# Three or five sets between fills instead of four in a fused attention and expert kernel

### Which function is being tuned?

```python
w = exp(weight_gen - max); w = w / (sum(w) + 1e-9)          # over the 7 taps
x = einsum('bshk,bskhg->bshg', w, windows of x)             # 16384 tokens x 192
h = x @ w_in                                                # 16384 x 2048
g = h * clip(h + 3, 0, 6) / 6
out = g @ w_out                                             # 16384 x 192
```

### What does the change do?

For all halves but the first, a table gives the order of the sets. Ten of the sixteen stretches of a half go from four sets to three (five stretches) or five (five stretches); with the two fives of before, one of which moves, a half has then five stretches of three sets, three of four, seven of five and the last of two. The number of sets of a half, the matmuls and the two fills are the same. A part of a tile stays with the kind of stretch, after the first or after the second fill, that it needs, because that decides which half of the rows it runs on. The groups of a tile are no longer side by side everywhere.

```diff
@@ -99,8 +99,31 @@
             (7, 1): both(12, 0)}[d, second_fill]
 
 
-def parts_after(d, second_fill):
-
+SETS_AFTER = {
+    (2, 0): ((0, 0, 0), (1, 0, 0), (0, 0, 1), (1, 0, 1)),
+    (2, 1): ((0, 1, 0), (0, 1, 1), (1, 1, 0), (1, 1, 1)),
+    (3, 0): ((2, 0, 0), (2, 0, 1), (3, 0, 0)),
+    (3, 1): ((2, 1, 0), (2, 1, 1), (3, 1, 0), (3, 0, 1), (4, 0, 0)),
+    (4, 0): ((3, 1, 1), (4, 1, 0), (4, 0, 1)),
+    (4, 1): ((4, 1, 1), (5, 0, 0), (5, 0, 1), (6, 0, 0), (6, 0, 1)),
+    (5, 0): ((5, 1, 0), (5, 1, 1), (6, 1, 0), (6, 1, 1), (7, 0, 0)),
+    (5, 1): ((7, 1, 0), (7, 0, 1), (8, 0, 0)),
+    (6, 0): ((7, 1, 1), (8, 1, 0), (8, 0, 1)),
+    (6, 1): ((8, 1, 1), (9, 0, 0), (9, 0, 1), (10, 0, 0), (10, 0, 1)),
+    (7, 0): ((9, 1, 0), (9, 1, 1), (10, 1, 0), (10, 1, 1), (11, 0, 0)),
+    (7, 1): ((11, 1, 0), (11, 0, 1), (12, 0, 0)),
+    (8, 0): ((11, 1, 1), (12, 1, 0), (12, 0, 1), (13, 0, 0)),
+    (8, 1): ((12, 1, 1), (13, 1, 0), (13, 0, 1), (14, 0, 0), (14, 0, 1)),
+    (9, 0): ((13, 1, 1), (14, 1, 0), (14, 1, 1), (15, 0, 0), (15, 0, 1)),
+    (9, 1): ((15, 1, 0), (15, 1, 1)),
+}
+
+
+def parts_after(q, d, second_fill):
+
+    if not in_first_round(q) or d >= FIRST_DUO + HALF_DUOS:
+        halves, place = divmod(d - FIRST_DUO, HALF_DUOS)
+        return [(TILES * halves + j, part, group) for j, part, group in SETS_AFTER[FIRST_DUO + place, second_fill]]
     h = d % HALF_DUOS
     before, recent, new = 2 * d - 4, 2 * d - 3, 2 * d - 2
     if second_fill:
@@ -760,9 +783,9 @@
         bank_free(q, 2 * d - 3, last)
         fill_first(q, d, last)
         starts = d % HALF_DUOS == FIRST_DUO
-        multiply(q, parts_after(d, 0), 1, None if starts else turns_before(q, d, 0))
+        multiply(q, parts_after(q, d, 0), 1, None if starts else turns_before(q, d, 0))
         fill_second(q, d, last)
-        multiply(q, parts_after(d, 1), 0, turns_before(q, d, 1))
+        multiply(q, parts_after(q, d, 1), 0, turns_before(q, d, 1))
 
     def first_fill(d):
 
@@ -795,7 +818,7 @@
     bank_free(0, 1)
     fill_first(0, FIRST_DUO)
     fill_second(0, FIRST_DUO)
-    multiply(0, parts_after(FIRST_DUO, 1), 0, 2)
+    multiply(0, parts_after(0, FIRST_DUO, 1), 0, 2)
 
     for d in range(FIRST_DUO + 1, FIRST_DUO + 1 + DUOS):
         for g in range(1, GROUPS):
@@ -807,7 +830,7 @@
             bank_free(0, 2 * d - 3)
             pe.wait_ge(s.attn_ready, attended(0, 1))
             transpose_half(0)
-            multiply(0, parts_after(d, 0), 1, turns_before(0, d, 0) - TRANSPOSE_PARTS)
+            multiply(0, parts_after(0, d, 0), 1, turns_before(0, d, 0) - TRANSPOSE_PARTS)
             transpose_half(1)
             multiply(0, both(2 * d - 3, 1), 0, turns_before(0, d, 1) - TRANSPOSE_PARTS)
         if d in (TRANSPOSE_DUO, TRANSPOSE_DUO + 1):
```

### What does the profiler show before the change?

How to read it: one execution, slowest core, us unless ns; L and a number is a source line. 1 busy time by engine, 2 the same in 40 slices (tenths; PEclk the granted TensorE clock), 3 DMA queues, 4 the chain that set the end, 5 groups by cost and what they waited for, 6 DMA issues and landing times.

```text
span 1149.2 us, 33881 instructions
## 1 busy us (share of the span) xinstructions
PE 1129.2 (98%) x13504; PEld 1114.5 (97%) x13504; DVE 786.9 (68%) x1419; ACT 665.2 (58%) x1273; POOL 784.3 (68%) x530
## 2 busy tenths in 40 slices
PE   7899999999999999999999999999999999999997
PEld 5799999999999999999999999999999999999997
DVE  7877766677767677666776767667676676666664
ACT  3555655656656556555655656556566556565554
POOL 5995987678675787757777576786757877576000
PEclk9999999999999999999999999999999999999999
DMA  9013031311303122031311213112031310211100
GB/s 239 10 43 99 28 82 31 97 41 41 81 16 97 41 78 60 22 75 41 97 41 41 70 27 97 41 55 74 22 83 41 89 49 26 63 41 41 43 15 15
DMA packets 57833, 65.97 MB, mean 57 GB/s; under 512 B 8399, under 2 KB 50895, under 8 KB 55883
## 3 DMA queue, kind: packets, MB, share of 16 engines
q1 hardware_dynamic: 57803, 65.55, 21.9%
HBM read 41.14 MB, written 24.38 MB: 57 GB/s over the span
## 4 chain that ended last, share of the span: by engine, by line
PE 95%; POOL 2%; DVE 2%; DMA 0%; ACT 0%; issue 0%; SPq 0%; DVEq 0%; POOLq 0%; ACTq 0%
PE sums L749 47%; PE work L719 15%; PE work L730 14%; PE work L731 9%; PE work L720 8%; PE sums L752 2%; POOL pool_prod L261 1%; POOL pool_acc L263 1%; DVE stage L644 1%; DMA x_first<-x_dram 0%; DVE g_lo L561 0%; POOL pool_acc L254 0%; DVE w_out L626 0%; DVE work L556 0%; ACT g_hi L460 0%
## 5 line engine op out<-in xcount | busy, mean ns | idle before, releaser
L749 PE MATMUL sums<-w_out,g_hi 64*128 64x384 f32 x4096 | 684.8, 351 | 3.7 <-DVE g_lo L561 3.3
L752 PE MATMUL sums<-w_out,g_lo 64*128 64x192 f32 x4096 | 635.8, 247 | 1.2 <-issue 1.2
L749 PEld LDWEIGHTS sums<-w_out,g_hi 64*128 64x128 f32 x4096 | 593.8, 184 | 8.5 <-DVE g_lo L561 4.8
L752 PEld LDWEIGHTS sums<-w_out,g_lo 64*128 64x128 f32 x4096 | 591.7, 187 | 0.0
L556 DVE SCALAR_TENSOR_TENSOR work<-relu,work 128x512 f32<-128x512 f32 x512 | 331.2, 692 | 300.3 <-ACT relu L455 299.5
L455 ACT ACTIVATE relu<-work 128x512 f32<-128x512 f32 x512 | 279.5, 601 | 314.8 <-PE work L731 311.3
L460 ACT CAST g_hi<-work 128x512 fp32r<-128x512 f32 x512 | 300.7, 587 | 82.3 <-DVE work L556 79.6
L561 DVE TENSOR_TENSOR g_lo<-work,g_hi 128x512 fp32r<-128x512 f32 x512 | 330.2, 687 | 14.1
L263 POOL TENSOR_TENSOR pool_acc<-pool_acc,pool_prod 128x768 f32<-128x768 f32 x155 | 288.3, 1860 | 0.0
L261 POOL TENSOR_TENSOR pool_prod<-x_in,w_soft 128x768 f32<-128x768 f32 x150 | 233.7, 1558 | 0.2
L719 PE MATMUL work<-xt_a,w_in 64*128 64x512 f32 x762 | 221.8, 397 | 3.4 <-DVE g_lo L561 2.3
(11 more groups left out here) (61 smaller groups left out, 1001.4 us busy)
## 6 DMA issues: line engine op xcount, KB each, us to landing
x_in<-x_dram SPq DMA_DIRECT2D x60, 336.0 KB, 5.7
turned_dram<-stage SPq DMA_DIRECT2D x30, 384.0 KB, 2.3
out_dram<-x_first SPq DMA_DIRECT2D x120, 96.0 KB, 1.8
stage<-turned_dram SPq DMA_DIRECT2D x120, 64.0 KB, 2.0
stage<-turned_dram SPq DMA_DIRECT2D x120, 32.0 KB, 1.8
w_raw<-weight_gen_dram SPq DMA_DIRECT2D x60, 56.0 KB, 5.9
w_out_raw<-moe_w_out_dram SPq DMA_DIRECT2D x1, 1152.0 KB, 14.4
x_first<-x_dram SPq DMA_DIRECT2D x2, 384.0 KB, 6.0
```

The costliest lines, as they stand in the source:

```text
L749: nc.tensor.matmul(t.sums[n][:, 0:2 * D], t.g_hi[rows, m % G_SLOTS, n * P:(n + 1) * P], t.w_out[rows, j, :], start=(j == 0 and part == 0), ...
L752: ins = nc.tensor.matmul(t.sums[n][:, D:2 * D], t.g_lo[rows, m % G_SLOTS, n * P:(n + 1) * P], t.w_out[rows, j, 0:D], start=False, stop=las ...
```

### What were the times without the change?

| what | before |
|---|---|
| median of the runs | 1151.33 us |
| profiled execution, its own time | 1150.99 us |
| its span | 1149.2 us |
| TensorE matmuls (PE) | 1129.2 us, 98% |
| TensorE weight loads (PEld) | 1114.5 us, 97% |
| VectorE (DVE) | 786.9 us, 68% |
| ScalarE (ACT) | 665.2 us, 58% |
| GpSimd (POOL) | 784.3 us, 68% |
| granted TensorE clock, mean share of full speed | 0.999 |
| chain that ended last: share on PE | 95% |
| one `gate` / one `g_lo` on VectorE | 692 / 687 ns |
| one `relu` / one `g_hi` on ScalarE | 601 / 587 ns |

### What happened to the run time?

The kernel needs nearly the same time, 0.20% more.

With the change the kernel takes 1153.74 us (median of 18 runs, 1152.16 to 1155.49), against 1151.55 us before (18 runs, 1149.53 to 1154.01). The ratio is 1.0020, with a 95% interval of 1.0013 to 1.0027: slower by 0.13 to 0.27%, some 2.2 us.

The account below looks back on a forecast made before the run. TensorE, busy 98% of the span, was taken to set the time. A three plus a five saves 0.005 us against two fours, 0.8 us over 155 pairs, giving 1150.5 us, range 1146.8 to 1153.0.

Parts of the forecast that it names:

- That TensorE sets the time and has no new wait: Whole execution: TensorE is busy 98% of the span; its waits for g's low parts, 3.3 and 2.3 us, leave room.
- The feared case: Fills one set later leave VectorE too little room; TensorE waits in two places of every half, adding 9 us, to 1160.
- That three sets and five sets together cost what two fours do: Per pair of stretches: 4.335 us against 4.34 for two fours, 0.005 us less; 0.8 us over 155 pairs.
- The straight line: Stretch time linear in sets, 0.285 us each: a three about 1.885 us, with a five of 2.45 making 4.335.
- That these lengths add up wherever they stand: Each half: lengths read in the kernel before were summed over five pairs in each of 31 halves, 0.8 us less.
- The size: Whole kernel: 0.8 us less, within run spread, readings allowing 2 or 3 us either way; chance 0.11 of slower by over 0.2%.

Follow-up runs that it names:

- cheaper order: The change's lengths reordered to 4 5 4 5 3 3 5 4 3 5 5 3 3 5 5 2: 1151.20 us, ratio 1.0003 to kernel before.
- dearer order: The change's lengths reordered to 4 5 3 5 3 4 5 3 5 3 4 5 3 5 5 2: 1156.67 us, ratio 1.0051 to kernel before.
- threes and fives in twos: The change with four three-five pairs instead of five, standing two together (3 3 5 5): 1150.35 us, ratio 0.9995 to the kernel before.

### Why was the prediction wrong?

The main cause of the loss is the order in which the lengths follow each other. A stretch is a fill and the sets behind it; by its sets it is called a three, a four or a five. Behind a three that was itself quick (1.88 to 1.89 us), or behind a four that was itself slow, TensorE does the next fill and its sets more slowly, with no wait at all: a five behind such a three takes 2.484 us where it takes 2.447 behind a five, a four 2.191 instead of 2.165, a three 1.904 instead of 1.880. Behind a slow three the next stretch is nearly quick again (a five 2.456). The change puts five of the sixteen stretches of a half into such places, and a sixth, the second of the half, is slow as well; that makes a half 34.867 us instead of 34.760. With exactly the same lengths in a cheaper order the kernel took 1151.2 us (34.780 us a half), as before the change; in a dearer order 1156.7 us (34.979).

- **That TensorE sets the time and has no new wait: right.** Its waits for the low part of g were 2.6 and 2.1 us after the change, 3.3 and 2.3 before. The feared case, g coming too late behind a late fill, did not happen.
- **That three sets and five sets together cost what two fours do: right as far as the lengths go.** Eleven threes in a row, with one set of each four left out, took 1.904 and 1.889 us by turns, 1.897 on average, and eleven fives in a row, with one set done twice, 2.447 us: 4.344 us against 4.346 for two fours. The straight line had given 4.335.
- **That these lengths add up wherever they stand: wrong, and this is the step that failed.** The five of 2.45 us had been read behind a four, and the three of 1.885 us was drawn between a two behind a four and fours behind fours. What the runs showed in its place: a three takes 1.880 to 1.920 us and a five 2.447 to 2.500, by what stands ahead of them. In the kernel before nearly every stretch stands behind a four, and no three stands there at all, so its rows could not show what comes behind a three. There was a hint: fours took 2.165 us behind a five and 2.173 behind a four. At the two decimals that the prediction read, both are 2.17 us; the difference repeats from half to half to the nanosecond.
- **The size.** The loss was put at nothing and 1.1 chances in ten were given to slower. 0.107 us a half is a third of a per cent of 34.76 us. Over 29 halves it came to 2.4 us in the traces: 28 of them lost 2.8 us together, and the last was 0.44 us shorter than before. In that one TensorE stands idle in one stretch for nothing that the profile shows, 0.7 us after the change and 1.2 before (the stretch took 2.86 us with three sets, 3.67 before with four). The range ended at 1153.0 us; 2 to 3 us either way had been allowed for in the sum, but by the errors of the readings and not by a cause.

What within TensorE makes a fill behind a short stretch slow is not settled. Some things can be ruled out from the traces. It isn't the order of the sets in a stretch: in the changed kernel three fives go through the same sequence of groups (1, 0, 1, 0, 1) and took 2.484, 2.456 and 2.500 us. It isn't the granted clock, which was 1.00 throughout the halves compared. The other engines at the time are an unlikely cause: in the kernel before, a second fill during which VectorE is idle for the most part and a first fill under its running `gate` took 0.95 and 0.94 us for their first four passes, and both stretches 2.173 us.

Nor do the two halves of the rows seem to do it to each other, for each of them has a pace of its own. All lengths here are those of the half of the rows whose matmuls are L743 and L754 (L720 and L731 before the change). These are the starts on both halves, in the changed kernel, of a three, of the five behind it and of the next fill:

```profile
420.36 0.42 PE L743 MATMUL work<-xt_a,w_in 64*128 64x512 f32 x1
...
420.48 0.41 PE L742 MATMUL work<-xt_a,w_in 64*128 64x512 f32 x1
...
422.28 0.42 PE L754 MATMUL work<-xt_a,w_in 64*128 64x512 f32 x1
...
422.37 0.41 PE L753 MATMUL work<-xt_a,w_in 64*128 64x512 f32 x1
...
424.74 0.41 PE L743 MATMUL work<-xt_a,w_in 64*128 64x512 f32 x1
...
424.85 0.42 PE L742 MATMUL work<-xt_a,w_in 64*128 64x512 f32 x1
```

On the one half of the rows the three and the five took 1.92 and 2.46 us, on the other, in the same microseconds, 1.89 and 2.48. The distance in time between the two does not matter either: a five behind a quick three took 2.484 us where they began 0.12 us apart (the change) and where they began 0.15 to 0.20 us apart (the dearer order). What is left is a state that the work on one half of the rows hands from a stretch to the next. Which part of TensorE holds it stays open; no run here looked into it.

### What carries over to other kernels?

When one engine does two kinds of work by turns without a wait, the time of a piece read in one sequence holds for that sequence: before pieces are moved, look in the trace whether the same piece takes the same time behind different neighbours, and take a repeatable difference of 8 ns in 2.17 us as a sign, not as an error. Where such a pace shows, tabulate the length by the predecessor and by whether that one was itself quick or slow, and add up whole sequences with it; here such a table gave two new orders of the same lengths, 0.2 us a half apart, within 0.04 us each. It does not give the beginning of a half, where other waits come in. The kernel before, with its long rows of fours, was as quick as any order tried (34.760 us a half, and 34.753 for threes and fives in twos), and needs no table.

### What had not been expected of the hardware

The pace of TensorE has a memory: behind the first gap of a fill, passes of 512 columns begin 227 ns apart in a stretch behind a five and up to 236 ns in one behind a quick three, at the same granted clock of 1.00 and with no idle time in the profile. Each half of the rows has this memory for itself: in the same microseconds one took 1.92 and 2.46 us for a three and a five, the other 1.89 and 2.48.

The two halves of the rows do not keep the order in which the program issues them. A pass of the second fill issues L753 and then L754, but in the changed kernel L754 starts first:

```profile
431.56 0.41 PE L754 MATMUL work<-xt_a,w_in 64*128 64x512 f32 x1
...
431.68 0.41 PE L753 MATMUL work<-xt_a,w_in 64*128 64x512 f32 x1
```

The Trainium skill, in the page "TensorE: Matmul & The Clock Gate", section "Part 3: Packing small matmuls — row/col tiling", says that matmuls start and end in program order and only weight loads are pulled ahead. The trace differs: the later one of the two starts 0.12 us earlier, and the measurement decides. The lengths above do not rest on it.
